# Reordering the slot phase of an attention, soft-MoE and FFN kernel

**Trace summary.** The page is one execution under the profiler, slowest core; times in us unless marked ns, Lnnn a source line. Parts: engine busy times, 40 slices in busy tenths (PEclk is TensorE's granted clock), DMA queues, the critical chain, the costliest instruction groups (busy, mean ns, idle before and its releaser), DMA issues.

```text
span 425.1 us, 7869 instructions
## 1 busy us (share of the span) xinstructions
PE 401.8 (95%) x2859; PEld 307.5 (72%) x2859; DVE 242.9 (57%) x677; ACT 218.4 (51%) x558; POOL 80.5 (19%) x64
## 2 busy tenths in 40 slices
PE   4799999999987989989899999999999999999996
PEld 3578787877776634433678888888888888888884
DVE  3788888888754534112999555454545445454520
ACT  2889898989753311102966435353444435344420
POOL 2365656564550010000052000000000000000000
PEclk9999999999999989999999999999999999999999
DMA  9699999999935699999700101010100001010101
GB/s 167 151 246 276 227 294 241 222 267 235 300 118 177 220 381 352 396 384 386 278 2 1 51 0 49 2 49 2 50 1 32 19 0 49 0 49 0 51 0 49
DMA packets 74946, 61.35 MB, mean 144 GB/s; under 512 B 58784, under 2 KB 58784, under 8 KB 73376
## 3 DMA queue, kind: packets, MB, share of 16 engines
q1 hardware_dynamic: 72800, 60.37, 47.3%
q10 hardware_dynamic: 2112, 0.52, 0.7%
HBM read 56.16 MB, written 4.72 MB: 143 GB/s over the span
## 4 chain that ended last, share of the span: by engine, by line
PE 81%; DMA 6%; ACT 4%; DVE 3%; SPq 2%; POOL 1%; issue 1%; ACTq 0%; POOLq 0%
PE psum L1231 15%; PE psum L1232 15%; PE psum L1233 15%; PE psum L962 5%; PE psum L1004 5%; PE psum L986 5%; PE psum L1212 4%; DMA win_sb<-in_moe_w_in 4%; PE psum L1135 3%; ACT probs L778 3%; PE psum L1156 2%; PE psum L1056 2%; PE psum L932 2%; DMA q_in<-in_q 1%; PE psum L969 1%; PE psum L946 1%
## 5 line engine op out<-in xcount | busy, mean ns | idle before, releaser
L1231 PE MATMUL psum<-wout_hi,act_hi 128*128 128x512 f32 x288 | 113.3, 393 | 1.7 <-DVE wout_lo L706 1.5
L1232 PE MATMUL psum<-wout_lo,act_hi 128*128 128x512 f32 x288 | 112.8, 392 | 0.0
L1233 PE MATMUL psum<-wout_hi,act_lo 128*128 128x512 f32 x288 | 112.1, 389 | 0.0
L730 DVE TENSOR_TENSOR sq_h<-relu_h 128x512 f32<-128x512 f32 x72 | 56.4, 783 | 78.6 <-ACT relu_h L883 78.5
L883 ACT ACTIVATE relu_h<-psum 128x512 f32<-128x512 f32 x72 | 43.1, 599 | 92.2 <-PE psum L1212 86.3
L478 POOL TENSOR_TENSOR probs<-probs,row_inv 128x1024 f32<-128x1024 f32 x31 | 59.2, 1928 | 53.5 <-DVE row_inv L574 53.5
L778 ACT ACTIVATE probs<-probs,row_min 128x256 f32<-128x256 f32 (+1 forms) x128 | 60.0, 470 | 12.3 <-DVE row_min L524 12.3
L1233 PEld LDWEIGHTS psum<-wout_hi,act_lo 128*128 128x128 f32 x288 | 54.1, 188 | 11.8
L1231 PEld LDWEIGHTS psum<-wout_hi,act_hi 128*128 128x128 f32 x288 | 54.1, 188 | 11.8 <-issue 1.9
L1232 PEld LDWEIGHTS psum<-wout_lo,act_hi 128*128 128x128 f32 x288 | 54.3, 189 | 8.7
L734 DVE TENSOR_TENSOR act_lo<-sq_h,act_hi 128x512 fp32r<-128x512 f32 x72 | 49.8, 692 | 5.0
(11 more groups left out here) (136 smaller groups left out, 412.7 us busy)
## 6 DMA issues: line engine op xcount, KB each, us to landing
ring<-in_moe_w SPq DMA_DIRECT2D x16, 1024.0 KB, 6.2
ring<-in_moe_w SPq DMA_DIRECT2D x4, 2048.0 KB, 11.6
out_x<-out_sb SPq DMA_DIRECT2D x9, 512.0 KB, 2.8
q_in<-in_q SPq DMA_DIRECT2D x32, 128.0 KB, 5.6
v_in<-in_v SPq DMA_DIRECT2D x32, 128.0 KB, 3.9
ring_late<-in_moe_w SPq DMA_DIRECT2D x2, 2048.0 KB, 8.9
ring_x<-in_moe_w SPq DMA_DIRECT2D x2, 2048.0 KB, 8.0
win_sb<-in_moe_w_in SPq DMA_DIRECT2D x4, 1024.0 KB, 14.0
```

The costliest lines, as they stand in the source:

```text
L730: nc.vector.tensor_tensor(sq_h[:, u % 2, :], relu_h[:, u % 2, :], relu_h[:, u % 2, :], ALU.mult).then_inc(sq_done, 1)
L1231: mm(to, hi, wout_hi[:, c, :], start=first_of, stop=False)
L1232: mm(to, hi, wout_lo[:, c, :], start=False, stop=False)
L1233: last = mm(to, lo, wout_hi[:, c, :], start=False, stop=last_of)
```

**Starting point.**

| | before |
|---|---|
| time, median of 3 runs | 430.41 us (430.1 to 431.81) |
| time of the profiled execution | 426.93 us |
| its span | 425.1 us |
| busy share PE, DVE, ACT, POOL | 95%, 57%, 51%, 19% |
| chain that ended last | PE 81%, DMA 6%, ACT 4%, DVE 3% |
| the slot phase, from the last logits to the first expert | about 134 to 155 us |

**Computes.**

```python
scores = scale * q @ k.T + alibi bias, masked to a causal window of 128
x = softmax(scores) @ v                  # (4, 8, 576, 64) -> x: 2304 x 512
logits = x @ phi                         # 2304 x 32
d = exp(logits - logits.max(0)); d /= d.sum(0) + 1e-9
slot_input = d.T @ x                     # 32 slots x 512, 4 slots for each of 8 experts
slot_out[e] = relu(slot_input[e] @ w1[e]) @ w2[e]      # 512 -> 1024 -> 512
c = exp(logits - logits.max(1)); c /= c.sum(1) + 1e-9
y = c @ slot_out
out = relu(y @ w_in)**2 @ w_out          # 512 -> 2048 -> 512
```

**Modification.** On VectorE the maximum of the logits comes ahead of the copy of token tile 2, and the copy of tile 4 behind those of e_tok. On ScalarE the exponentials come ahead of the copy of tile 3. TensorE transposes the logits (lgT) before the last slot inputs instead of before the second. The slots leave PSUM in two copies of two 128-column parts each, for the slot inputs and for the slot outputs, and each half of the fold matmuls waits for its own. Ahead of and behind the fold matmuls of the slot inputs stand 5 and 3 transposes whose output nobody reads (`keep_warm`), as the kernel already had around those of the slot outputs.

```diff
+BK_WARM = 5
# VectorE
             take_x(0)
-            take_x(2)
             dve.wait_ge(lg_done, 1)
             nc.vector.tensor_reduce(slot_max4[:, :], lg_rows, AX_XY, ALU.max).then_inc(max4_ready, 1)
...
             nc.vector.memset(lgT[:, S:QT * P], 0.0).then_inc(lgT_ready, 1)
-            take_x(4)
+            take_x(2)
             dve.wait_ge(eT_ready, 1)
...
             nc.vector.tensor_copy(e_tok[0:TAIL, 4, :], psum[0:TAIL, 2, 0:P]).then_inc(etok_ready, 1)
+            take_x(4)
             take_x(6)
...
-            nc.vector.tensor_scalar(slots_sb[:, :].rearrange("r (c x) -> r c x", c=DC),
-                                    psum[:, 0, :].rearrange("r (x c) -> r c x", c=DC), slot_scale[:, 0:1], None, ALU.mult
-                                    ).then_inc(si_ready, 1)
+            for c in (0, 2):
+                nc.vector.tensor_scalar(slots_sb[:, P * c:P * c + 2 * P].rearrange("r (c x) -> r c x", c=2),
+                                        psum[:, 0, :].rearrange("r (x c) -> r c x", c=DC)[:, c:c + 2, :],
+                                        slot_scale[:, 0:1], None, ALU.mult).then_inc(si_ready, 1)
...
-            nc.vector.tensor_copy(slots_sb[:, :], psum[:, BK_E2, :]).then_inc(so_ready, 1)
+            for c in (0, 2):
+                nc.vector.tensor_copy(slots_sb[:, P * c:P * c + 2 * P], psum[:, BK_E2, P * c:P * c + 2 * P]
+                                      ).then_inc(so_ready, 1)
# ScalarE
             take_x(1)
-            take_x(3)
             act.wait_ge(negmax_ready, 1)
             nc.scalar.activation(eT[:, :].rearrange("p (a x) -> p a x", a=2), psum[:, 0:2, 0:S // 2], ACT.Exp, bias=neg_max[:, 0:1],
                                  accum_out=exp_sum[:, 0:1]).then_inc(eT_ready, 1)
+            take_x(3)
             take_x(5)
# TensorE
+            def keep_warm(n):
+                for _ in range(n):
+                    nc.tensor.transpose(psum[:, BK_WARM, 0:P], ident[:, :], ident[:, :])
...
             pe.wait_ge(max4_ready, 1)
+            pe.wait_ge(xD_taken, 2)
             nc.tensor.transpose(psum[0:1, BK_SMALL, 0:P], slot_max4[:, 0:1], ident[:, :]).then_inc(maxrow_done, 1)
...
-            for t in range(QT):
-                last = nc.tensor.transpose(psum[:, (2, 7)[t // 4], P * (t % 4):P * (t % 4) + P],
-                                           lgT[:, P * t:P * t + P], ident[:, :])
-            last.then_inc(lgtok_done, 1)
             slot_inputs(1)
...
             for m in range(XSLOTS + 8, QT * B):
                 tokens_in_rows(m)
+            for t in range(QT):
+                last = nc.tensor.transpose(psum[:, (2, 7)[t // 4], P * (t % 4):P * (t % 4) + P],
+                                           lgT[:, P * t:P * t + P], ident[:, :])
+            last.then_inc(lgtok_done, 1)
             slot_inputs(4)
-            pe.wait_ge(si_ready, 1)
+            keep_warm(5)
             for c in range(DC):
+                if c % 2 == 0:
+                    pe.wait_ge(si_ready, c // 2 + 1)
                 last = mm(psum[:, 1, NS * c:NS * c + NS],
                           slots_sb[:, P * c:P * c + P], fold[:, 0:NS],
                           start=True, stop=True)
             last.then_inc(siT_done, 1)
+            keep_warm(3)
             pe.wait_ge(siT_ready, 1)
...
             keep_warm(5)
-            pe.wait_ge(so_ready, 1)
             for c in range(DC):
+                if c % 2 == 0:
+                    pe.wait_ge(so_ready, c // 2 + 1)
```

More of the change, by code:

```diff
@@ L1168, in comb_turn @@
                 last.then_inc(ct_done, 1)
-            def keep_warm(n):
-                for _ in range(n):
-                    nc.tensor.transpose(psum[:, 0, 0:P], ident[:, :], ident[:, :])
             for e in range(E + 2):
```

**Predicted.** TensorE's order was taken to bound the kernel where the change acts, and behind it the weight loads. Terms of 0.6, 0.7, 0.4 and 1.45 us summed to 3.1, with 2.6 kept: 427.8 us, range 426.3 to 429.4.

**Effect.** The kernel now needs 0.59% less time.

The changed kernel takes 427.1 us (median of 22 executions, 422.97 to 430.4) against 430.06 us for the kernel before beside it (22 executions). The ratio is 0.9941, with a 95% interval of 0.9917 to 0.9965: 0.59%, or 2.5 us of 430.06. It is taken over the fast executions alone (20 of the 22 of the changed kernel), so it isn't the quotient of the two medians, which lie 3.0 us apart. In a second comparison, of 12 executions with 23 of the kernel before, it was 0.9942 (0.9906 to 0.9977).

A forecast was written before the change was run, and what follows sets the result against it.

The forecast's parts named there:

- I estimate 2.6 us kept: At the end of the kernel: of 3.1 us gained at the first experts, 2.6 us were expected to remain.
- The reordering of the slot phase: Slot phase, about 134 to 155 us: three gains of 0.6, 0.7 and 0.4 us, put at 1.7 us together.
- maximum and exponentials: Slot phase: the maximum stood behind an unneeded copy of 0.69 us; moved up by over 1 us, 0.6 us kept.
- the logit transposes: Slot phase: five transposes (0.76 us) leave PE's chain at 142.44 for its wait for the last token copy, 0.7 us.
- the split copy: Slot inputs: with two copies of the scaled slots, four of 8 matmuls overlap the second copy, 0.4 us.
- The stall ahead of tile 7: Slot phase: PE stalls on the bank of token copy 4 before tile 7, leaving 0.6 us of the first gain.
- The clock at the first experts: First expert matmuls: half clock made 64 matmuls take 5.31 us; full clock was to save 1.45 us.
- the full clock would stay: After the slot-phase gaps: unread transposes fill both gaps, so full clock was expected to stay; 1.45 us at the first experts.
- the end moves only as the transfers move: End of the kernel: transfers set it; their triggers come about 0.6, 1.3 and 3 us earlier, 2.6 us kept.
- the load of win_sb ends the chain: Behind the experts: this load was taken to end the chain, for 15.02 us up to 200.95.
- the split of the slot-output copy: Behind the experts: the copy split was said to be hidden by the load of win_sb, with no gain counted.
- Room in the stream: Weight transfers at 160 to 162 us: 283 GB/s against 410, so earlier triggers could move the loads.

**Why the prediction was right.**

The forecast was 427.8 us, 2.6 us less than before; measured were 427.1 us and a ratio of 0.9941, 2.5 us of 430.06. The main cause of the gain is that the slot phase is shorter and lets the expert weights be issued sooner: with the three reorderings and none of the added unread transposes the ratio is 0.9954 (0.9922 to 0.9987), 2.0 us by the middle value. The first expert starts 1.78 us earlier behind the end of attention (21.98 against 23.76 us), the weight loads that wait for transposed tiles, used slots and finished experts are issued 0.8 to 3.4 us earlier, and expert 7, which waits for its weights in every trace taken, starts at 51.44 and 50.45 us in two traces of the changed kernel against 53.11 and 53.97 in two of the kernel before. The middle values differ by 2.6 us. Over all 14 traces expert 7 starts the sooner the earlier the load of ring item 11 is issued, the one that waits for the first expert: issued at 24.0 to 24.3 us it starts at 50.5 to 51.4 (7 traces), at 24.7 to 25.8 at 51.4 to 53.3 (4 traces), at 27.3 to 27.4 at 53.1 to 54.6 (3 traces). No run held the loads back alone, so that the gain passes through their issue times is what these traces agree with, not what an experiment isolates. The FFN behind it took 218.9 to 219.0 us in all traces.

That the forecast comes within 0.1 us of 2.5 is in part luck. "I estimate 2.6 us kept" of 3.1 wasn't worked out from rows, two of its terms were off in opposite ways, as told below, and nothing on record sets the kept share to better than the interval of the ratio, about 1 us either way.

- The reordering of the slot phase was put at 1.7 us: 0.6 for maximum and exponentials, 0.7 for the logit transposes, 0.4 for the split copy. Undone one at a time they measured 0.82, 0.68 and 0.32 us at the first expert, and 1.78 together. The stall ahead of tile 7 that I took off the first term was there, 0.48 us.
- The clock at the first experts was put at 1.45 us. The 64 matmuls fell from 5.31 to 3.66 us, 1.65 us. That it counts fully toward the end isn't borne out. The kernel before with only the eight unread transposes had the same fast 64 matmuls, but expert 7 started at 53.19 us, as before, and the time ratio was 1.002 (0.9985 to 1.0056). The changed kernel without them was at 0.9954 (0.9922 to 0.9987). So the order of the work carries a gain by itself, and the unread transposes alone carry none that can be measured. The order gave about 2.0 us where its 1.7 was put into the sum, the clock at the first experts little or nothing of its 1.45; what the transposes add on top of the order, 0.5 us by the middle values, isn't told apart from nothing.
- That the full clock would stay once the gaps are filled held at the first experts and failed at a place that I didn't name. In the changed kernel's first trace PE came earlier to a wait that the transfers set, waited 3.52 us instead of 1.75, and ran the 32 matmuls behind it in 3.41 us instead of 1.93, at half clock. It didn't spoil the forecast, because the kernel before does the same in a second trace (2.58 us of wait, then 2.96 us for the 32 matmuls). The trace that I had read showed only one of its two usual stretches of half clock: its mean clock was 0.995, that of the second trace 0.992, and 18 of 22 further executions had 0.990 to 0.992.
- That the end moves only as the transfers move was right up to expert 7's weights: 2.78 us of unread transposes put on PE just ahead of them left expert 7 at 51.38 us. That the load of win_sb ends the chain was right in the trace before and wrong in the first one after, where PE never waited for it. In the second trace after, with expert 7 earlier and at full clock, it was again the last to come. So the split of the slot-output copy, put at nothing, shortens the stretch from the last expert matmuls to the fold matmuls by about 0.3 us in every trace (2.47 or 2.48 us against 2.73 to 2.80), and is hidden only where win_sb comes last.
- Room in the stream (283 GB/s at 160 to 162 us) was no measure of what could be gained. Moving 1 MB of loading forward by itself started expert 7 at 50.66 us, inside the two values of the changed kernel, since the next load waits for the first expert to be done; a hole of 296 GB/s opened there.

What stays open: how the 2.5 us divide among the three reorderings, since each undone alone gave 0.9954 to 0.9956 with intervals of 0.3%; and what half clock behind expert 7's wait costs in the mean. With 24 unread transposes in that wait one trace was 1.7 us shorter, but the time ratio was 0.9931 (0.9901 to 0.996), not told apart from 0.9941, and in the kernel before 16 such transposes gave 1.0007 (0.997 to 1.0045). The timed executions point to a price without isolating it. Of the 20 of the changed kernel that the ratio uses, the 4 with a mean clock of 1.00 took 424.1 us on average, the 9 at 0.996 426.6, and the 7 at 0.990 to 0.994 428.5; of 32 of the kernel before on one chip, the 9 at 0.996 took 427.6 us and the 23 at 0.990 to 0.992 429.4. Weights that come late would both lengthen an execution and give the clock a longer wait to fall in, so this shows no cause. The changed kernel also runs at a higher mean clock than the one before (0.9956 against 0.9917 on average in a second comparison of the two), and how much of the 2.5 us that is worth is part of the same open question.

**What to carry to other kernels.**

Where a phase of compute triggers the loads that a later wait needs, its gain arrives through the issue times of those loads: compare the issues and the landing, from a common origin such as the last instruction ahead of the change, and not the spans. Filling PE's gaps ahead of a wait that transfers set frees no time by itself; it only makes the wait longer, and the clock may then fall there. Look at a second trace of the kernel before, or at the mean clock of its executions, before pricing a stretch of half clock: one trace may show fewer of them than most executions have.

**What was not expected of the hardware.**

- In one trace the clock fell within eight short matmuls that stood behind an idle time of 0.60 us (granted 1.00 up to 152.1 us, 0.50 from 152.3 on; the 64 matmuls behind them took 5.03 us), and in another it held over the same matmuls and the same gaps of 0.60 and 0.38 us (3.66 us). It held over a wait of 2.54 us and fell 0.7 us behind the end of one of 2.58 us. The page "TensorE: Matmul & The Clock Gate" of the Trainium skill, section "What's actually happening", says that the moment at which the clock rises under sustained matmuls varies between runs; these traces show more than that, namely that whether it falls at all can vary too.
- After waits of 3.48, 3.97 and 4.55 us for expert 7's weights, in three kernels, the 32 matmuls took 3.64 us in each, against 1.93 with the clock up, and 24.0 to 24.3 us passed from there to the first FFN matmul, against 21.4 with the clock up and the win load in time.
- The attention phase, which no edit touched, ended anywhere from 130.8 to 136.7 us over the traces. That is more than the whole effect of the change.
